# Banded attention in front of two expert layers: scores from split q and k, and two key blocks merged into one

## The edit

q and k are each split into a high part (a copy rounded to fp32r by ScalarE) and a low part (what is left, subtracted by GpSimd). A score is now the sum of three fp32r products (high by high, high by low, low by high), which alternate between the two heads. VectorE then overwrites, by a predicated copy in PSUM, the own block's scores above the diagonal with those of the block before, so that one set of 128 columns and the 4 sinks (132 columns) goes through the mask, the exponential and the transposes. After the transposes GpSimd writes a copy of them in which the columns of the block before are zero; the values are the whole set by the block before, plus the cut set by the difference of the two blocks, which GpSimd also computes. Constants, semaphores and the sink products of one more unit follow from this.

```diff
@@ -28,7 +28,8 @@
     PAIRS = HEADS // 2
     UNITS = PAIRS * BLOCKS
     DV = D + 1
-    SUNK = BLOCKS - 2
+    NARROW = SINKS + P
+    SUNK = BLOCKS - 1
     SROWS = SINKS * SUNK
     NB = N // S
     HB = HEADS // NB
@@ -110,15 +111,20 @@
         def sf(name, shape, dt=F32):
             return f.enter_context(nc.sbuf_tensor(name, shape, dt))
 
-        mask = sf("mask", [P, 3, WIDE])
+        mask = sf("mask", [P, 3, NARROW])
+        above = sf("above", [P, P], I32)
+        above_f = sf("above_f", [P, P])
         qk_raw = sf("qk_raw", [P, 3, QK])
+        qk_hi = sf("qk_hi", [P, 2, QK], F32R)
+        qk_lo = sf("qk_lo", [P, 2, QK], F32R)
         v_raw = sf("v_raw", [P, 2, 2, BLOCKS, D])
         v_one = sf("v_one", [P, 2, 2, BLOCKS, DV])
+        v_step = sf("v_step", [P, 2, 2, SUNK, DV])
         v_band = sf("v_band", [64, PAIRS, SUNK, DV])
         band_form = sf("band_form", [64, SUNK, DV])
-        s_neg = sf("s_neg", [P, 3, 2, WIDE])
+        s_neg = sf("s_neg", [P, 3, 2, NARROW])
         s_min = sf("s_min", [P, 2, BLOCKS, 2])
-        probs = sf("probs", [P, 2, BLOCKS, WIDE])
+        probs = sf("probs", [P, 2, BLOCKS, NARROW])
         p_den = sf("p_den", [P, 2, BLOCKS])
         p_rec = sf("p_rec", [P, 2, BLOCKS])
         p_sink = sf("p_sink", [P, 2, 4, 32])
@@ -344,13 +356,13 @@
         def _(sp):
             def load_pair(i):
                 if i >= 3:
-                    sp.wait_ge(scores, 2 * BLOCKS * (i - 2))
+                    sp.wait_ge(qk_low, 2 * (i - 2))
                 sp.dma_start(qk_raw[:, i % 3, :], qk_t[2 * i:2 * i + 2, :, :].rearrange("n d s -> (n d) s")
                              ).then_inc(kq_loaded[i % 3], 16)
 
             def load_v(i):
                 if i >= 2:
-                    sp.wait_ge(v_ready, i - 1)
+                    sp.wait_ge(step_ready, i - 1)
                 sp.dma_start(v_raw[:, i % 2], v[2 * i:2 * i + 2].rearrange("n p b d -> p n b d")
                              ).then_inc(v_loaded[i % 2], 16)
 
@@ -492,6 +504,8 @@
             nc.gpsimd.iota(token_f[:, :, 1], pattern=[[1, TILES]], base=0, channel_multiplier=0, allow_small_or_imprecise_dtypes=True)
             nc.gpsimd.memset(ident[:], 0.0)
             nc.gpsimd.memset(mask[:], 0.0)
+            nc.gpsimd.memset(above_f[:], 0.0)
+            nc.gpsimd.memset(v_step[:], 0.0)
             nc.gpsimd.memset(v_one[:], 1.0)
             nc.gpsimd.memset(p_sink[:], 0.0)
             link(nc.gpsimd.memset(band_form[:], 0.0))
@@ -503,18 +517,13 @@
 
             fill = MASKED / D ** -0.5
 
-            for m, lo in ((0, 0), (1, STEP), (2, STEP)):
-                nc.gpsimd.affine_select(out=mask[:, m, lo:lo + P], in_=mask[:, m, lo:lo + P], compare_op=ALU.is_ge,
-                                        fill=fill, base=0, pattern=[[-1, P]], channel_multiplier=1)
-
-            for m in (1, 2):
-                nc.gpsimd.affine_select(out=mask[:, m, 0:P], in_=mask[:, m, 0:P], compare_op=ALU.is_gt,
-                                        fill=fill, base=WINDOW - P, pattern=[[1, P]], channel_multiplier=-1)
-
-            link(nc.gpsimd.memset(mask[:, 1, P:STEP], fill))
-            for m in (0, 1):
-                last = nc.gpsimd.memset(mask[:, m, 0:SINKS], 0.0)
-            link(last)
+            nc.gpsimd.affine_select(out=mask[:, 0, 0:P], in_=mask[:, 0, 0:P], compare_op=ALU.is_ge,
+                                    fill=fill, base=0, pattern=[[-1, P]], channel_multiplier=1)
+            nc.gpsimd.affine_select(out=mask[:, 1, 0:SINKS], in_=mask[:, 1, 0:SINKS], compare_op=ALU.is_ge,
+                                    fill=fill, base=0, pattern=[[-1, SINKS]], channel_multiplier=1)
+            link(nc.gpsimd.affine_select(out=above_f[:], in_=above_f[:], compare_op=ALU.is_ge,
+                                         fill=1.0, base=0, pattern=[[-1, P]], channel_multiplier=1))
+            link(nc.gpsimd.memset(mask[:, 0, 0:SINKS], 0.0))
             halves = [band_form[32 * a:32 * a + 32, :, D] for a in range(2)]
             for at in halves:
                 last = nc.gpsimd.affine_select(out=at, in_=at, compare_op=ALU.is_gt, fill=1.0, base=0,
@@ -530,21 +539,49 @@
                 if i >= 2:
                     pool.wait_ge(pv_done, (i - 1) * BLOCKS)
                 nc.gpsimd.tensor_copy(v_one[:, i % 2, :, :, 0:D], v_raw[:, i % 2]).then_inc(v_ready, 1)
+                nc.gpsimd.tensor_tensor(v_step[:, i % 2, :, :, 0:D], v_raw[:, i % 2, :, 1:BLOCKS],
+                                        v_raw[:, i % 2, :, 0:SUNK], ALU.subtract).then_inc(step_ready, 1)
+
+            def cut_window(t):
+                i, u = t // BLOCKS, t % BLOCKS
+                if u in BY_DVE:
+                    pool.wait_ge(copied_dve, len(BY_DVE) * i + BY_DVE.index(u) + 1)
+                else:
+                    pool.wait_ge(copied_act, len(BY_ACT) * i + BY_ACT.index(u) + 1)
+                nc.gpsimd.affine_select(out=pt[:, u, 2 * P:4 * P].rearrange("p (a q) -> p a q", a=2),
+                                        in_=pt[:, u, 0:2 * P].rearrange("p (a q) -> p a q", a=2), compare_op=ALU.is_ge,
+                                        fill=0.0, base=0, pattern=[[0, 2], [1, P]], channel_multiplier=-1).then_inc(cut, 1)
 
             def pack_sinks(i):
                 pool.wait_ge(exp_done, 2 * (i + 1) * BLOCKS)
                 if i >= 2:
                     pool.wait_ge(turned, (i - 1) * BLOCKS + 1)
                 nc.gpsimd.tensor_copy(p_sink[:, i % 2, 0:2, 0:SROWS].rearrange("p a (u s) -> p a u s", s=SINKS),
-                                      probs[:, :, 2:BLOCKS, P:STEP]).then_inc(sink_packed, 1)
+                                      probs[:, :, 1:BLOCKS, 0:SINKS]).then_inc(sink_packed, 1)
+
+            def low_part(i, lo, hi, n):
+                pool.wait_ge(qk_high, 2 * i + n)
+                if i >= 2:
+                    pool.wait_ge(scores, 2 * (i - 1) * BLOCKS)
+                nc.gpsimd.tensor_tensor(qk_lo[:, i % 2, lo:hi], qk_raw[:, i % 3, lo:hi], qk_hi[:, i % 2, lo:hi],
+                                        ALU.subtract).then_inc(qk_low, 1)
 
             def band_attention():
-                with_ones(0)
-                with_ones(1)
+                for i in range(2):
+                    low_part(i, 0, S, 1)
+                    low_part(i, S, QK, 2)
+                    with_ones(i)
                 for i in range(PAIRS):
-                    pack_sinks(i)
-                    if i + 2 < PAIRS:
-                        with_ones(i + 2)
+                    for u in range(1, BLOCKS):
+                        if u == BLOCKS - 1:
+                            pack_sinks(i)
+                        cut_window(i * BLOCKS + u)
+                        if u == 1 and 1 <= i < PAIRS - 1:
+                            low_part(i + 1, 0, S, 1)
+                        if u == 2 and 1 <= i < PAIRS - 1:
+                            low_part(i + 1, S, QK, 2)
+                        if u == 4 and 1 <= i < PAIRS - 1:
+                            with_ones(i + 1)
 
             def all_keys():
                 nc.gpsimd.iota(a_dist[:], pattern=[[-1, S]], base=0, channel_multiplier=1, allow_small_or_imprecise_dtypes=True)
@@ -621,27 +659,40 @@
         def _(act):
             def exp(t):
                 i, u = t // BLOCKS, t % BLOCKS
-                w = P if u == 0 else WIDE
+                w = P if u == 0 else NARROW
                 if i >= 1:
                     act.wait_ge(turned, t - BLOCKS + 1)
-                    if u == 2:
+                    if u == 1:
                         act.wait_ge(sink_packed, i)
                 for a in range(2):
                     act.wait_ge(masked, 2 * t + a + 1)
                     nc.scalar.activation(probs[:, a, u, 0:w], s_neg[:, t % 3, a, 0:w], ACT.Exp,
                                          bias=s_min[:, i % 2, u, a:a + 1], scale=-1.0).then_inc(exp_done, 1)
 
+            def high_part(i, lo, hi):
+                if lo == 0:
+                    act.wait_ge(kq_loaded[i % 3], 16 * (i // 3 + 1))
+                    if i >= 2:
+                        act.wait_ge(scores, 2 * (i - 1) * BLOCKS)
+                nc.scalar.copy(qk_hi[:, i % 2, lo:hi], qk_raw[:, i % 3, lo:hi]).then_inc(qk_high, 1)
+
             def copy_turned(t):
                 i, u = t // BLOCKS, t % BLOCKS
                 act.wait_ge(turned, t + 1)
                 if i >= 1:
                     act.wait_ge(pv_done, t - BLOCKS + 1)
-                nc.scalar.copy(pt[:, u, :], pt_bank[t % 2][:]).then_inc(copied_act, 1)
+                nc.scalar.copy(pt[:, u, 0:2 * P], pt_bank[t % 2][:, 0:2 * P]).then_inc(copied_act, 1)
 
             def band_attention():
+                for i in range(2):
+                    high_part(i, 0, S)
+                    high_part(i, S, QK)
                 for t in range(UNITS + 1):
+                    i, u = t // BLOCKS, t % BLOCKS
                     if t < UNITS:
                         exp(t)
```

(63 more changed lines are left out.)

## The program it belongs to

```python
def _attn_ref(q, k, v, n_sink, window):        # q, k, v: (4, 8, 768, 64)
    scores = scale * np.matmul(q, k.transpose(0, 1, 3, 2))
    rel = pos[:, None] - pos[None, :]
    keep = is_sink | ((rel >= 0) & (rel < int(window)))
    scores = np.where(keep, scores, -1000000000.0)
    scores = scores - np.max(scores, axis=-1, keepdims=True)
    a = np.exp(scores)
    a = a / (np.sum(a, axis=-1, keepdims=True) + 1e-09)
    return np.matmul(a, v).astype(np.float32)
# then: x = mixture of experts (attention output), out = dense pair (x), all float32
```

## The kernel as it stood

| | before |
|---|---|
| median of 3 runs | 1169.37 us (1168.92 to 1170.41) |
| profiled execution: time, span | 1169.48 us, 1167.6 us |
| TensorE (PE) busy in the span | 1099.3 us, 94% |
| VectorE (DVE) busy | 426.1 us, 36% |
| ScalarE (ACT) busy | 386.0 us, 33% |
| GpSimd (POOL) busy | 127.2 us, 11% |
| from 80 to 110 us, inside attention: PE, DVE, ACT, POOL busy | 30.00, 17.22, 17.14, 2.28 us |

### Its profile

How to read it: one execution, slowest core, us unless ns; L and a number is a source line. 1 busy time by engine, 2 the same in 40 slices (tenths; PEclk the granted TensorE clock), 3 DMA queues, 4 the chain that set the end, 5 groups by cost and what they waited for, 6 DMA issues and landing times.

```text
span 1167.6 us, 17935 instructions
## 1 busy us (share of the span) xinstructions
PE 1099.3 (94%) x6226; PEld 912.5 (78%) x6227; DVE 426.1 (36%) x1054; ACT 386.0 (33%) x754; POOL 127.2 (11%) x155
## 2 busy tenths in 40 slices
PE   6999999945999999999977999999999999999998
PEld 4777777624888998899966887887887887887886
DVE  4545555584122233222336333223323223323222
ACT  3555555513112233211433442222222222222222
POOL 4000000028100012000214231000000100000000
PEclk9999999966999999999998999999999999999999
DMA  7565560537931215111112002001000100000000
GB/s 242 162 204 175 169 207 11 218 106 280 401 114 36 72 36 180 59 49 36 36 62 65 1 20 81 10 1 47 27 1 36 36 0 36 0 0 36 1 1 36
DMA packets 44419, 95.92 MB, mean 82 GB/s; under 512 B 7376, under 2 KB 11472, under 8 KB 43856
## 3 DMA queue, kind: packets, MB, share of 16 engines
q1 hardware_dynamic: 40368, 82.14, 20.9%
q0 software_dynamic: 4000, 13.11, 3.4%
HBM read 54.35 MB, written 40.89 MB: 82 GB/s over the span
## 4 chain that ended last, share of the span: by engine, by line
PE 89%; DVE 3%; DMA 2%; ACT 2%; POOL 1%; issue 1%; POOLq 0%; SPq 0%; DVEq 0%; ACTq 0%
PE banks L1405 21%; PE banks L1391 21%; PE banks L1340 13%; PE banks L1353 12%; PE banks L1205 7%; PE banks L1167 5%; PE banks L1186 5%; DMA w_raw<-in_w 2%; PE banks L1292 1%; PE banks L1328 1%; PE banks L1378 1%; PE banks L1216 1%; DVE g_lo L1134 1%; DVE g L1131 1%; ACT relu L737 1%
## 5 line engine op out<-in xcount | busy, mean ns | idle before, releaser
L1131 DVE SCALAR_TENSOR_TENSOR g<-relu,banks 128x512 f32<-128x512 f32 x96 | 66.1, 688 | 286.1 <-ACT relu L737 286.1
L737 ACT ACTIVATE relu<-banks,three 128x512 f32<-128x512 f32 x96 | 66.1, 689 | 294.2 <-PE banks L1391 294.2
L1405 PE MATMUL banks<-w_out_hi,g_hi 128*128 128x512 f32 x384 | 152.7, 398 | 2.9 <-DVE g_lo L1134 2.9
L1391 PE MATMUL banks<-yt_hi,w_in_hi 128*128 128x512 f32 x384 | 149.5, 389 | 1.5 <-DVE yt_lo L1113 1.5
L1405 PE MATMUL banks<-w_out_lo,g_hi 128*128 128x512 f32 x384 | 149.8, 390 | 0.0
L1405 PE MATMUL banks<-w_out_hi,g_lo 128*128 128x512 f32 x384 | 149.7, 390 | 0.0
L1391 PE MATMUL banks<-yt_hi,w_in_lo 128*128 128x512 f32 x384 | 149.5, 389 | 0.0
L1391 PE MATMUL banks<-yt_lo,w_in_hi 128*128 128x512 f32 x384 | 149.4, 389 | 0.0
L1340 PE MATMUL banks<-xe_hi,w_hi 128*128 128x256 f32 x448 | 128.8, 287 | 6.2 <-DVE xe_lo L1065 4.3
L1340 PE MATMUL banks<-xe_lo,w_hi 128*128 128x256 f32 x448 | 127.7, 285 | 0.0
L1340 PE MATMUL banks<-xe_hi,w_lo 128*128 128x256 f32 x448 | 127.6, 285 | 0.0
(11 more groups left out here) (189 smaller groups left out, 1624.0 us busy)
## 6 DMA issues: line engine op xcount, KB each, us to landing
qk_raw<-in_qk_t SPq DMA_DIRECT2D x16, 778.0 KB, 5.7
w_raw<-in_w SPq DMA_DIRECT2D x24, 512.0 KB, 12.3
x_sorted<-zeros SPq DMA_DIRECT2D x20, 512.0 KB, 7.0
xe<-x_sorted SPq DMA_DIRECT2D x14, 512.0 KB, 4.0
y_sorted<-ye SPq DMA_DIRECT2D x14, 512.0 KB, 3.0
v_raw<-in_v SPq DMA_DIRECT2D x16, 384.0 KB, 8.2
x_plain<-x_all SPq DMA_DIRECT2D x4, 1536.0 KB, 13.0
out_y<-od SPq DMA_DIRECT2D x6, 1024.0 KB, 4.3
```

Source lines behind the costliest of these rows:

```text
L737: nc.scalar.activation(relu3[:, j % 2, :], bank[j % 2][:], ACT.Relu, bias=three[:]).then_inc(f_relu, 1)
L1131: nc.vector.scalar_tensor_tensor(g6[:, j % 2, :], relu3[:, j % 2, :], 6.0, bank[j % 2][:], ALU.min, ALU.mult).then_inc(g6_ready, 1)
L1391: last = nc.tensor.matmul(bank[j % 2][:], w[:, c, j * P:(j + 1) * P], y[:, p, c, :], start=n == 0, stop=n == 3 * KC - 1)
L1405: last = nc.tensor.matmul(bank[4 + r][:], g[:, j % 2, r * P:(r + 1) * P], w[:, j, :], start=j == 0 and n == 0, stop=j == J2 - 1 and n == 2)
```

## On the chip

The edit cost 11.4% of the run time.

| | before | after |
|---|---|---|
| median | 1169.89 us (1168.92 to 1172.19, 4 runs) | 1303.05 us (1302.29 to 1305.76, 4 runs) |
| profiled execution: span | 1167.6 us | 1301.6 us |
| PE, DVE, ACT, POOL busy | 1099.3, 426.1, 386.0, 127.2 us | 1218.2, 439.3, 387.1, 239.5 us |

The changed kernel is slower: the ratio is 1.1139, with a 95% interval from 1.1116 to 1.1163, or 133 us.

A forecast was written before the change was run, and what follows sets the result against it. Attention was to be bound by the loop through GpSimd, 13.0 us a pair against 12.42: +8 us for fourteen pairs, about +6 at the start, 4 given back, about +10 in sum. Forecast 1179 us, range 1155 to 1203.

The forecast's parts named there:

- waits for GpSimd: Next pair's first score waits for both low parts: +0.6 us for fourteen pairs, +8 us; about +10 us in all.
- TensorE's prices: TensorE's work in attention: about 2.5 us a pair saved, so TensorE alone would need 9.8 to 10 us.
- the later first score: Before the attention loop: the first two pairs' low parts and value steps delay it by about 6 us.
- The transposes that the merge saves: TensorE in attention: half of the transposes go, saving about 0.2 us a unit.
- The loop through GpSimd: Between pairs in attention: cuts and low parts run in order before the next first score; period 13.0 us, not 12.42.
- TensorE's stretch up to the end of block 1's transposes: From a pair's first score: three stretches of values 1.4 + 1.9 + 1.9, five scores, four transposes; about 7.3 us.
- From there to the next score: Rest of the loop: copy 0.6, cut 0.4, low part 2.0, cut 0.4, low part 2.0, signals 0.3 us.
- A smaller term: the scores: TensorE, 260-wide score to the transposes: three one-pass products on two row halves take about 0.35 us instead of 0.64.
- The strongest counter-case: GpSimd subtractions take half the estimate: loop closes at 11 us, time near 1151 us; chance of faster 0.27.

## Looking back

### Why the prediction was wrong, and what held

**The outcome.** The kernel took 1303.05 us, 133 us more than before, where 1179 us had been forecast. "Slower" was right, but for a small reason (waits for GpSimd that were to add about 10 us); the large one was not in the sum, so the direction was right for the most part by luck.

**The step that failed: TensorE's prices.** The forecast priced TensorE's work by the trace of the kernel before, where the engine ran at 2.4 GHz in all but the opening, and summed that TensorE alone would need 9.8 to 10 us a pair; that the clock could stay down was not among its cases. After the change it ran through all of attention at 1.2 GHz: 16 instructions of value products of unchanged shape took 3.44 us instead of 1.82, and a pair 20.40 us instead of 12.42. Attention lost 123 us so, and the later first score (15.73 us against 10.03, forecast as about 6) another 5.7.

**Why the clock stayed low.** The merge halves the transposes. With each transpose run a second time for nothing, and nothing else changed, the clock rose in the first pair, at 21.0 us in the profiled execution, and a mean granted clock of 0.86 to 0.90 in each of four executions says that it had risen, and fallen again, in all of them; the changed kernel has 0.98 in all four, and its first full clock on record is at 351 us, behind attention. With GpSimd's subtractions for later pairs (the low parts) left out as well, the clock stayed up in the profiled execution: the kernel took about 1174 us in four of five (the fifth took 1282.4). The same kernel without the second transposes took 1297.0 us in its one execution, at the low level with TensorE never idle. More work made it 123 us faster. The split scores are not the cause by themselves: with the split alone, and four transposes a unit, the clock rose at about 22 us and the one execution took 1178.8 us. With the merge alone, its scores in fp32 from the unsplit q and k, it stayed low to 331.8 us in the profiled execution (1309.8 us), and two more took 1317 us, but a fourth took 1177.3. So with the transposes halved the rise mostly fails. The transposes that the merge saves, which looked like pure gain, were work that had let the clock rise; they are not the only work that can, since running the scores twice raised it too.

**The loop through GpSimd: there, near its forecast partly by luck, and harmless at the low clock.** The forecast saw a loop: the cut of block 1 (GpSimd's copy with the block before zeroed), the low part of q, the cut of block 2 and the low part of k must all end on GpSimd before the next pair's first score, and a period of 13.0 us was computed from it. The parts were 0.41, 1.81, 0.41 and 1.86 us (forecast 0.4, 2.0, 0.4, 2.0). In the changed kernel with each transpose run twice, one pair ran at the high clock and took 14.10 us, with 1.87 us of waiting for the low part; three units of doubled transposes lie in that loop, some 0.22 us each, which leaves about 13.4. But two errors cancel in that agreement. TensorE's stretch up to the end of block 1's transposes had been put at 7.3 us, and took 9.2 (23.26 to 32.47), or some 8.5 without the added transposes: the forecast counted five scores and four transposes, where four scores and nine transposes lie, and its 2.1 us for them stood against 3.5. From there to the next score it had 5.7 us, and 4.9 passed (32.47 to 37.36). At 1.2 GHz TensorE is so late that the wait shrinks to 0.38 us a pair, and taking the low parts out of the loop saved only 6 us (one execution).

**What that wait would have done.** Where the clock had risen, it fell behind this wait: with the scores run twice after 1.58 us of it, with the transposes run twice after 1.87 us, and those kernels took 1350 and 1320 us. In both it came back once and fell again, behind 0.80 and 1.20 us. With the transposes run twice and no low parts in the loop it did not fall in the profiled execution. The split alone, with waits of 0.56 us a pair, kept the clock. So the change has two faults in a row: it does not let the clock rise, and, as far as these kernels with more work show, would not hold it.

**A smaller term: the scores.** From the first product of a 260-wide score to the transposes 0.35 us had been forecast for the three products, from no row that the prediction names, against 0.64 before. At the high clock it was 0.55 us (31.26 to 31.81 with the transposes doubled): the first of the three sets takes 0.23 us to the next and the last 0.21 to the transposes, and only the middle one 0.11. The saving is 0.09 us a unit and not 0.3. So even at 2.4 GHz and with no low parts to wait for, the kernel with doubled transposes needed 12.16 us a pair, some 1.1 of it for the added transposes, against 12.42 before; the 11.1 us that are left stand against the 9.8 to 10 of the forecast.

**The strongest counter-case as put** (subtractions at half their price, 1151 us) did not occur: GpSimd's two subtractions took 1.81 and 1.86 us where 2.0 had been forecast for each.

**What stays open.** Whether the clock would hold in the changed kernel, with two transposes a unit, once it had risen and no wait for a low part was left, was not tried. The execution of the merge alone that took 1177.3 us has a mean granted clock of 0.97, so no long fall is on record there, but it was not profiled. Which property of the stream the clock answers to is not settled either: doubled scores raised it as doubled transposes did. Nor is it known why one execution in four of the merge alone was short (1177.3 us) and one in five with the doubled transposes and no low parts long (1282.4 us).

### What to carry to other kernels

Before a saving on TensorE is counted, price the stage at both clock levels: a stage that saves half its transposes and stays at 1.2 GHz can lose more than it saved (here 20.40 against 12.42 us a pair). "TensorE busy 100%" does not show the level; compare the same instruction's duration, or the instructions per microsecond, with another stage or kernel. When less work on TensorE is wanted all the same, shorten the waits first: here the clock fell behind single waits of 0.8 to 1.9 us even where it had risen, and was kept with 0.56 us.

### What the runs showed of the hardware that had not been expected

- In the changed kernel without low parts in the loop, TensorE was busy 280 us of 280 (40 to 320 us) and stayed at 1.2 GHz; having no idle time was not enough to raise its clock.
- The clock that was lost did not simply come back. With the transposes run twice it rose at 21.0 us, fell at 38.1, came back at 55.1 and fell at 58.5, and then the same stream of work stayed at 0.50 to 341.9 us, with TensorE waiting for no low part; in the same kernel without low parts in the loop it stayed up from 22.5 us through attention.
- In the changed kernel the granted-clock column read 1.00 over some 325 us in which the durations show 1.2 GHz (16 instructions of value products in 3.44 us against 1.82), so it may not be read alone before the first change that it records.
- Two heads on the two halves of TensorE's rows ran side by side: the two products of a 260-column set start within 0.003 us of each other, and the next set starts 0.12 us later at 2.4 GHz and 0.22 us at 1.2 GHz.
